# Places of routed rows: sums over blocks of rows made by accumulated TensorE products in place of a VectorE scan

### What is the reference?

```python
def _moe_ref(x, w_gate, w_local, w1, w2):
    ...
    for b in range(B):
        prev_e = -1
        for s in range(S):
            fresh_e = int(np.argmax(logits[b, s]))
            if s == 0 or local_gate[b, s] < 0.5:
                e = fresh_e
            else:
                e = prev_e if prev_e >= 0 else fresh_e
            prev_e = e
            ...
            h = np.maximum(x[b, s] @ w1[e], 0.0)
            out[b, s] = p[e] * (h @ w2[e])
```

### What was edited?

The two tables that TensorE made (sums over all 128 rows of a block, and places inside a block) are replaced by one accumulated table: the product with the causal matrix for places inside a block, and for every distance d of blocks a product with ones, added to the blocks that come d later. Phase 0 has 8 such products and phase 1 has 4. Beside these, 8 (4) products into another bank sum the phase's rows of each expert. VectorE adds the regions or the ends of the phase before, picks by the one-hot table, and sums straight into the integer table of places; the ends are added behind that. The scan, its two copies, the last cast and the scan's constant tables go. One argument is dropped where engines load counts into registers, so that the values are checked against their bounds when the kernel runs.

```diff
         def load_many(eng, a, b, most):
             return nc.values_load_multi_w_load_instructions(
-                meta[0:1, a:b], engines=(eng.engine,), min_val=0, max_val=most,
-                skip_runtime_bounds_check_because="counts of rows that there are, and of their tiles")[1]
+                meta[0:1, a:b], engines=(eng.engine,), min_val=0, max_val=most)[1]
...
-                for g in goes_on:
-                    pool.memset(g[:], 1.0)
+                pool.memset(unit[:], 1.0)
...
-                for g in goes_on:
-                    pool.memset(g[:, :, 0:1], 0.0)
...
                 q = slice(*PHASES[ph])
                 n = q.stop - q.start
+                before = ends[ph - 1] if ph else region
+                at_ = pos[:, :, 0:n]
                 dve.wait_ge(s_cnt, ph + 1)
-
-                dve.tensor_copy(tot[ph][:, :, 0], inc[ph - 1][:, :, PHASES[ph - 1][1] - PHASES[ph - 1][0]] if ph else region[:])
-                link(dve.tensor_copy(tot[ph][:, :, 1:], bank[6][:, 0:E * n].rearrange("p (e t) -> p e t", e=E)))
-                link(dve.tensor_tensor_scan(inc[ph][:].rearrange("p e t -> p (e t)"), goes_on[ph][:].rearrange("p e t -> p (e t)"),
-                                            tot[ph][:].rearrange("p e t -> p (e t)"), 0.0, ALU.mult, ALU.add))
+                link(dve.tensor_tensor(at_, bank[6][:, 0:E * n].rearrange("p (e t) -> p e t", e=E),
+                                       before[:].unsqueeze(2).broadcast_to([P, E, n]), ALU.add))
+                link(dve.tensor_tensor(at_, at_, oh[ph][:], ALU.mult))
+                with nc.allow_low_precision(reason="whole numbers under 2 ** 24, one of them not zero, summed in float32"):
+                    dve.tensor_reduce(cpos[:, q], at_.rearrange("p e t -> p t e"), AX_X, ALU.add)
+                dve.drain().then_inc(s_pos, 1)
+                dve.wait_ge(s_all, ph + 1)
+                link(dve.tensor_tensor(ends[ph][:], before[:], bank[3][:, 0:E], ALU.add))
                 if ph == NPH - 1:
-                    dve.tensor_copy(meta[:, M_ENDS:M_ENDS + E], inc[ph][0:1, :, n]).then_inc(s_ends, 1)
-                at_ = pos[:, :, 0:n]
-                link(dve.tensor_tensor(at_, inc[ph][:, :, 0:n], bank[6][:, 128:128 + E * n].rearrange("p (e t) -> p e t", e=E), ALU.add))
-                link(dve.tensor_tensor(at_, at_, oh[ph][:], ALU.mult))
-                link(dve.tensor_reduce(ec[:, q], at_.rearrange("p e t -> p t e"), AX_X, ALU.add))
-                link(dve.tensor_copy(cpos[:, q], ec[:, q]))
-                dve.drain().then_inc(s_pos, 1)
+                    dve.tensor_copy(meta[:, M_ENDS:M_ENDS + E], ends[ph][0:1, :]).then_inc(s_ends, 1)
...
                 n = PHASES[ph][1] - PHASES[ph][0]
-                ohv = oh[ph][:].rearrange("p e t -> p (e t)")
+                places_ = bank[6][:, 0:E * n].rearrange("p (e t) -> p e t", e=E)
                 pe.wait_ge(s_oh, ph + 1)
-                pe.matmul(bank[6][:, 0:E * n], onesb[:], ohv, start=True, stop=True)
-                pe.matmul(bank[6][:, 128:128 + E * n], causalb[:], ohv, start=True, stop=True).then_inc(s_cnt, 1)
+                pe.matmul(places_, causalb[:], oh[ph][:], start=True, stop=False)
+                for d in range(1, n):
+                    last = pe.matmul(places_[:, :, d:n], onesb[:], oh[ph][:, :, 0:n - d], start=False, stop=(d == n - 1))
+                last.then_inc(s_cnt, 1)
+                for t in range(n):
+                    last = pe.matmul(bank[3][:, 0:E], onesb[:], oh[ph][:, :, t], start=(t == 0), stop=(t == n - 1))
+                last.then_inc(s_all, 1)
```

More of the change, by code:

```diff
@@ L106, in program @@
         oh = [sb(f"oh{i}", [P, E, b - a], BF16) for i, (a, b) in enumerate(PHASES)]
-        tot = [sb(f"tot{i}", [P, E, b - a + 1]) for i, (a, b) in enumerate(PHASES)]
-        inc = [sb(f"inc{i}", [P, E, b - a + 1]) for i, (a, b) in enumerate(PHASES)]
-        goes_on = [sb(f"goes_on{i}", [P, E, b - a + 1]) for i, (a, b) in enumerate(PHASES)]
+        ends = [sb(f"ends{i}", [P, E]) for i in range(NPH)]
+        unit = sb("unit", [P, 1])
         region_i = sb("region_i", [P, E], I32)
@@ L257, in program @@
         s_oh = sem("onehot_made")
-        s_cnt = sem("counts_made")
+        s_cnt = sem("places_in_experts_made")
+        s_all = sem("counts_made")
         s_sub = sem("logits_shifted")
@@ L640, in _ @@
                     n = PHASES[0][1] // B * P
-                    act.activation(keep[:, 0:n], bank[6][0:B, 0:n], ACT.Relu, bias=goes_on[0][0:B, 0, 1:2], scale=-1.0).then_inc(s_keep, 1)
+                    act.activation(keep[:, 0:n], bank[6][0:B, 0:n], ACT.Relu, bias=unit[0:B, :], scale=-1.0).then_inc(s_keep, 1)
                 if i >= 2:
@@ L901, in _ @@
             places(1)
-            link(dve.tensor_tensor(cnt[:, 2, :], inc[1][0:1, :, PHASES[1][1] - PHASES[1][0]], region[0:1, :], ALU.subtract))
+            link(dve.tensor_tensor(cnt[:, 2, :], ends[NPH - 1][0:1, :], region[0:1, :], ALU.subtract))
             link(dve.tensor_tensor_scan(cnt[:, 1, :], ones[:], cnt[:, 2, :], 0.0, ALU.mult, ALU.add))
```

### Where does the old version spend its time?

How to read it: one execution, slowest core, us unless ns; L and a number is a source line. 1 busy time by engine, 2 the same in 40 slices (tenths; PEclk the granted TensorE clock), 3 DMA queues, 4 the chain that set the end, 5 groups by cost and what they waited for, 6 DMA issues and landing times.

```text
span 403.2 us, 7428 instructions
## 1 busy us (share of the span) xinstructions
PE 371.2 (92%) x2792; PEld 344.3 (85%) x2792; DVE 218.5 (54%) x410; ACT 146.4 (36%) x296; POOL 135.4 (34%) x134
## 2 busy tenths in 40 slices
PE   7899999601999999999999999999999999999993
PEld 7788888501999999999999998889988899888993
DVE  6987668568275563737556696973224632233010
ACT  1556667400446373544637364521012310122000
POOL 5999872474506153260615210501100001000010
PEclk9999999955899999999999999999999999999998
DMA  6999950154958767495652702400000000100000
GB/s 195 401 399 387 381 221 2 62 198 146 383 170 343 262 250 286 163 369 180 260 199 78 274 3 51 149 2 20 29 31 0 2 20 21 39 1 2 20 36 24
DMA packets 17017, 61.06 MB, mean 151 GB/s; under 512 B 2128, under 2 KB 9808, under 8 KB 14672
## 3 DMA queue, kind: packets, MB, share of 16 engines
q10 hardware_dynamic: 2592, 29.89, 19.7%
q1 hardware_dynamic: 11952, 22.72, 16.3%
q0 software_dynamic: 2432, 7.92, 5.1%
HBM read 49.42 MB, written 11.10 MB: 150 GB/s over the span
## 4 chain that ended last, share of the span: by engine, by line
PE 86%; POOL 3%; DMA 2%; issue 2%; DVE 2%; SPq 2%; ACT 1%; DVEq 0%; ACTq 0%; POOLq 0%
PE bank L1233 24%; PE bank L1235 24%; PE bank L1234 23%; POOL xsort L523 3%; PE bank L1154 2%; PE bank L1182 2%; PE bank L1176 2%; PE bank L1195 2%; DMA vn<-in_rows_v 2%; PE bank L1213 1%; PE bank L1206 1%; PE bank L1245 1%; PE bank L1228 1%; PE bank L1164 1%; DVE split L373 1%
## 5 line engine op out<-in xcount | busy, mean ns | idle before, releaser
L368 ACT CAST split<-raw 128x1024 fp32r<-128x1024 f32 (+1 forms) x60 | 59.3, 1006 | 0.0
L1233 PE MATMUL bank<-xT,split 128*128 128x256 f32 x192 | 55.2, 287 | 3.8 <-DVE xT L936 3.8
L373 DVE TENSOR_TENSOR split<-raw,split 128x1024 fp32r<-128x1024 f32 (+1 forms) x40 | 53.1, 1349 | 3.6 <-DMA xsort<-X,cpos 1.8
L1235 PE MATMUL bank<-xT,split 128*128 128x256 f32 x192 | 55.0, 286 | 0.0
L1234 PE MATMUL bank<-xT,split 128*128 128x256 f32 x192 | 55.0, 286 | 0.0
L602 POOL DMA_INDIRECT out<-orow,cpos x12 | 11.7, 974 | 127.1 <-DVE orow L1065 127.1
L373 POOL TENSOR_TENSOR split<-raw,split 128x1024 fp32r<-128x1024 f32 (+1 forms) x20 | 46.8, 2363 | 11.4 <-ACT split L368 11.3
L1233 PE MATMUL bank<-split,h2T 128*128 128x384 f32 x144 | 48.6, 338 | 0.0
L1235 PE MATMUL bank<-split,h2T 128*128 128x384 f32 x144 | 48.2, 335 | 0.0
L1234 PE MATMUL bank<-split,h2T 128*128 128x384 f32 x144 | 48.2, 334 | 0.0
L729 ACT ACTIVATE h2T<-bank 128x512 fp32r<-128x512 f32 x36 | 21.5, 598 | 72.8 <-PE bank L1235 70.7
(11 more groups left out here) (163 smaller groups left out, 683.4 us busy)
## 6 DMA issues: line engine op xcount, KB each, us to landing
raw<-in_wexp ACTq DMA_DIRECT2D x16, 1536.0 KB, 9.1
tin<-in_rkT SPq DMA_DIRECT2D x12, 512.0 KB, 6.9
kr<-in_rows_kr SPq DMA_DIRECT2D x12, 384.0 KB, 7.5
raw<-in_wch ACTq DMA_DIRECT2D x2, 2304.0 KB, 9.5
xsort<-zeros SPq DMA_DIRECT2D x8, 388.0 KB
X<-xsort SPq DMA_DIRECT2D x8, 388.0 KB, 6.1
ysort<-yrow POOLq DMA_DIRECT2D x8, 388.0 KB, 7.2
X<-ysort SPq DMA_DIRECT2D x3, 776.0 KB, 6.1
```

The source lines that it names most:

```text
L368: act.copy(hi, src).then_inc(s_hi, 1)
L373: eng.tensor_tensor(lo, src, hi.bitcast(F32), ALU.subtract).then_inc(s_lop if c < POOL_CK else s_lod, 1)
L1233: pe.matmul(dst, stationary[0], moving[0], start=first, stop=False)
L1235: return pe.matmul(dst, stationary[1], moving[0], start=False, stop=last)
```

### How fast was the old version?

| what | value |
| --- | --- |
| median of 3 runs | 405.97 us (405.06 to 406.09) |
| profiled execution, span | 403.2 us |
| TensorE busy | 371.2 us, 92% of the span |
| VectorE, ScalarE, GpSimd busy | 218.5, 146.4, 135.4 us |
| chain that ended last: PE, POOL, DMA, issue, DVE | 86%, 3%, 2%, 2%, 2% |
| granted TensorE clock, mean | 0.968 |

### Did it help?

The edit cost 0.91% of the run time.

| | kernel before | changed kernel |
| --- | --- | --- |
| median | 405.97 us (9 runs, 404.99 to 407.91) | 410.13 us (9 runs, 407.62 to 410.86) |
| ratio, 95% interval | | 1.0091 (1.0069 to 1.0113): slower by 3.7 us |
| profiled execution, span | 403.2 us | 407.0 us |
| instructions of the span | 7428 | 7581 |
| TensorE busy; mean granted clock | 371.2 us; 0.968 | 372.9 us; 0.962 |

The account below looks back on a forecast made before the run. Bound taken: a serial chain of VectorE's phase 0 places, twelve GpSimd scatters and the last one's landing, before TensorE's first expert product. 405.97 - 0.65 (what remains of 0.83) gave about 405.3 us, range 404.4 to 406.6 us.

Parts of the forecast that it names:

- the routing chain: VectorE's places of phase 0: dropping copies, scan and last cast takes 0.83 us, of which 0.65 us remain after phase 1.
- TensorE's added products: Phase 0: some 14 added small products delay TensorE by 0.9 us; phase 1's places come 0.1 to 0.2 us later.
- the bounds checks run beside the splits of the weights and are hidden: Register loads of counts, 1.30 us on VectorE's queue: checks lengthen them but should be hidden, adding nothing to the sum.
- The rival that was named: Checks hold up TensorE's or VectorE's first tile, or sorted rows' loads, by 2 to 3 us: 407.7 us; slower: chance 0.14.

### Why was the prediction wrong?

**What was right: the routing chain.** It was said that dropping the two copies, the scan and the last cast takes 0.83 us from VectorE's steps in phase 0, and that 0.65 us of it reach the end. From the addition of the eleventh block's rows to the first scatter it went from 3.85 us (71.45 to 75.30) to 2.96 us (72.45 to 75.41): 0.89 us. From that addition to the first expert product, the kernel before takes 29.13 us. The changed routing takes 28.16 to 28.23 us in seven profiles, of the change itself and of its variants: 0.9 us less, more than forecast. In the first profile of the changed kernel it took 28.78 us, since there the granted clock fell during the last block's gate products (1.45 us, against 0.84 us) and phase 1's places came late, so that the ninth scatter waited 0.88 us instead of 0.30. Two further profiles of variants gave 28.37 and 29.60 us; in the latter the granted clock was 0.50 from 74 to 76 us, the attention's products ran longer (1.65 and 1.95 us where they take 1.08), and the twelfth block came late.

**A term that was too large: TensorE's added products.** It was said that fourteen added products would hold TensorE up by 0.9 us, priced at 62 ns each from four tiny products in a row. All sixteen of phase 0 ran in 0.57 us, about 36 ns each, and the block behind them came 0.4 us later (the twelfth block's rows were added 5.03 us behind the eleventh's, where it was 4.62). In the seven profiles this loss did not reach the scatters; in the three others the ninth scatter waited 0.46, 0.88 and 1.71 us for phase 1's places, instead of 0.30.

**The step that failed: that the bounds checks run beside the splits of the weights and are hidden,** and so stand at nothing in the sum. (A split cuts an expert's weights into two parts for TensorE, on ScalarE, VectorE and GpSimd.) This was read off VectorE's queue, and for the compute engines it holds within the noise: with the checks on all engines but SyncE, whose counts were masked, the kernel took 407.13 us, ratio 1.0018 (0.9992 to 1.0044) to the kernel before. The prediction did not look at SyncE, which computes nothing and only asks for transfers. There the checks stand between the first sorted rows and everything that is loaded after them. They take 0.25 us for each of ten counts. The request for the second tile's rows moved from 6.9 to 10.1 us behind that for the first rows: 2.6 us of it in the counts, the rest because the transfer of zeros that SyncE waits for in between landed later.

**The main cause** is that this delay moves a small load that is needed soon behind a large one that is not. The experts work through the sorted rows in tiles of 256; the first tile is the first expert's, the second tile the second expert's, and SyncE asks for its rows when the zeros behind that expert's last row (its zero tail) have landed. Before, the second tile's rows (388 KB) were asked for 0.6 us ahead of the third expert's weights and copied 3.75 us later. With the change they were asked for 2.7 us behind these 3 MB, landed 10.4 us later, and TensorE stood still for 2.3 us in one profile and 3.56 us in another. Four runs show it:

- The change with SyncE's checks alone taken out (its counts masked) took 406.14 us, ratio 1.0002, where the whole change took 409.68 us beside it. In its slowest execution, 409.68 us, the rows were still asked for 0.17 us behind the weights, and there the gap was 3.56 us.
- The change with all checks, and the weights asked for 4 to 5 us later, took 404.88 us, ratio 0.9964 (0.9937 to 0.9991), though SyncE asked almost as late as with the change (9.8 us behind the first rows, against 10.1).
- The change with all checks, and SyncE's first rows and second tail asked for ahead of the counts, took 405.44 us, ratio 0.9976 (0.9949 to 1.0004).
- With SyncE's checks made twice it took 416.16 us, for then the zero tail was behind the weights as well, and TensorE's gap was 6.46 us.

Why the rows are slow behind the weights is in the packets that the DMA engines moved: nothing of the rows for about 3.5 us, and then, until the weights are through, about one packet of 1.5 KB for each of 12 KB (88 against 87 packets in 3 us), which is 12% of the bytes.

**Why the loss is 3.7 us and not the 1.5 us of the checks alone** (407.74 us, ratio 1.0037). With the checks alone the copy of the landed rows came at 112.29 us, between two of VectorE's splits, and the gap was 1.7 us at full clock. The changed kernel's copy came at 113.69 us in its repeat, just behind the start of a split on VectorE, and took 1.80 us instead of 0.82; the gap became 3.56 us, and then the granted clock was halved for 3.4 us, another 1.7 us. Less the 0.9 us that the routing gives, that makes 4.4 us, an estimate from one profile, against 3.2 and 3.7 us measured (ratios 1.0079 and 1.0091). That this is what the typical run of the changed kernel has is read from its two profiles (spans 407.0 and 409.5 us, runs from 407.6 to 411.2 us), not from an experiment of its own. The copy began 13.5 and 13.9 us behind the weights' request with the change, and 12.4 and 12.7 us with the checks alone. The traces show where the difference lies, though not its cause: with the change SyncE's queue ends in a thin trail of about 15 packets per us from 113 us until 113.8 and 113.9 us, a sixteenth of the 230 to 250 per us at 111 us, as if one of the sixteen DMA engines were behind; with the checks alone nothing is left from 113 us on.

**The rival that was named** (checks that hold up the sorted rows' loads by 2 to 3 us, 407.7 us) named the right place, with a chance of 0.14 for all slower ends, but not the mechanism: it let the delay itself count, and a delay of that size cost nothing once the weights were asked for later (404.88 us). That its 407.7 us lie close to the 407.74 us of the checks alone is luck.

**What stays open**: why the late rows move nothing at all for their first 3.5 us, and what holds back the last packets with the change. How they are served after that is not open. The Trainium skill says in "DMA: Bandwidth & Descriptors", Queues, rings and completion order, that each DMA engine takes a packet from each queue in turn; by the sizes of the packets (1.5 and 12 KB) that gives the rows an estimated one ninth of the bytes, and the trace agrees, with 0.14 of 1.21 MB from 107 to 110 us. What the routing part is worth in the timed runs is 0.4 to 1.5 us by two pairs in which the rows were ahead of the weights (405.44 against 405.85 us, and ratios 0.9964 against 1.0000), with intervals that touch or overlap; the 0.9 us rest on the profiles.

### What carries over to other kernels?

A check of a loaded value is an instruction in every queue that loads it; price it in the queue that issues DMAs and not only in those that compute, by what stands behind it and by which large transfer it lets pass. Where two engines ask for transfers within a microsecond of each other, and one is small and needed first, make the order certain: here either asking for the small one first or holding the large one back brought back the loss. Holding it back gave 404.88 us against 406.52 us of the kernel before, the only clear gain; with both mends, in another batch, it was 405.04 against 406.04 us and not clear. A gap that a late transfer opens does not cost its length alone: in one profile here the late copy ran into a split, which lengthened it by 1.0 us, and the clock behind the gap cost another 1.7 us.

### What did the runs show of the hardware?

- The check of one loaded count takes about 0.25 us in SyncE's queue; ten took from 94.4 to 96.9 us in the changed kernel.
- Rows asked for 0.27 us ahead of 3 MB of another queue were copied 3.95 us later (5.64 us in a profile with 0.22 us), and those asked for 0.17 us behind them 13.3 us later. The Trainium skill states in "DMA: Bandwidth & Descriptors", Issuing engines are not separate DMA queues, that transfers of all issuing engines run on the same sixteen DMA engines and interleave; the traces agree: a queue of their own gave the rows no way past, and from 107 to 110 us both queues moved the same number of packets, 88 and 87, with 0.14 and 1.07 MB.
- GpSimd's copy of 128x768 took 0.82 us alone, and 1.80, 1.69 and 1.36 us where it began during a split on VectorE; in each it ended 0.67 to 0.68 us behind the split's end. Where the copy was first (113.82 us in the changed kernel's first profile) it kept its 0.82 us, and the split that began on VectorE 0.18 us into it, with GpSimd's own next split beside its second half, took 1.73 us, where the split before it took 1.23. The Trainium skill says in "GPSIMD Engine Reference", Key points, that GpSimd contends with VectorE instructions that have two SBUF inputs; the split has two, and the traces agree.
- Behind TensorE gaps of 3.56 us the granted clock was 1.2 GHz for 3.4 us in all three profiles that had one; behind gaps of 1.4 to 2.3 us, in four profiles, it stayed at 2.4 GHz. With the gap of 6.46 us it was 1.2 GHz for 6.8 us, 1.8 us of them still in the gap.
- Two kernels in which VectorE masked the loaded counts to five bits, one register operation each, had 6 us without work in VectorE's queue at the experts' last tile, where the kernel before has 0.6 us. With checks on SyncE and masks elsewhere the kernel took 413.80 us, 6.1 us more than with checks on all engines; the changed kernel with masks everywhere took 411.22 us, ratio 1.0129. In both, four 8 KB transfers of the instruction queue fall in and just behind that stretch, where the kernel before has one; that they are the cause was not tested. With the masks on SyncE alone no such wait shows.
